# Attention heads in pairs of nine tiles with a shared short tile, GpSimd's low parts in two instructions of 288 columns

## The chip, the cores and the metric

The kernel runs on one core of one Trainium2 chip. The metric is the device time of one execution in microseconds (us); smaller is better. The median of three runs before the change is 1031.9 us.

## What is computed

Three stages follow one another; the change touches the first one only.

```python
# 1: attention, batch 4, 8 heads, 576 positions, head size 64 (32 heads in all)
scores = scale * q @ k.T
thresh = max(scores, axis=-1) - tau
scores = where(scores >= thresh, scores, -1e9)
attn = exp(scores - max); attn = attn / (sum(attn) + 1e-9)
x = attn @ v                                  # read on as 2304 tokens of 512
# 2: x = ((x @ w_a) * (x @ w_b)) @ w_out      # inner size 1536
# 3: h = x @ w_in; h * softmax(h), layer norm, gain; @ w_out   # inner size 1024
```

## The kernel before, in words

Every product is made in float32r from a high and a low part of each operand, so that one product is two or three matmuls. There is no generic scheduler: five streams are written out by hand, one for each engine and one for SyncE's DMA queue (SP), and they meet at semaphores.

**The tiles of a head.** 576 positions are four tiles of 128 rows and one of 64 (`NT` = 5, `rows(t)`). For each tile of each head:

- `scores` (TensorE, L1006 and L1007, 4 matmuls of 288 columns) makes queries by keys into the single PSUM place `s_ps`. VectorE's `score_max` (L767) takes the row maximum from it; the next `scores` waits for that.
- When a head's five maxima are there, ScalarE (`high_max`, L572) and GpSimd (`low_max`, L490) split them, VectorE turns them (`turn_max`, L775), and SP stores them to DRAM (`store_max`, L312) and loads them back as two rows of the operands `ops` (`load_max`, L317).
- `scores_t` (TensorE, L1021 and L1022, 4 matmuls) makes keys by queries with the maximum subtracted by those rows. Its PSUM places are two, so tile n waits until tile n - 2 was masked. A head's first `scores_t` waits for the loaded maxima.
- ScalarE takes the exponential (`exps`, L551) into `prob`; VectorE masks it (`mask`, L782), still reading the PSUM tile; ScalarE rounds it to the high part `p_hi` (`high_probs`, L559); GpSimd subtracts for the low part `p_lo` (`low_probs`, L482), one instruction of 576 columns. `prob`, `p_hi` and `p_lo` have five buffers each.
- `values` (TensorE, L1042) multiplies by v: three parts of two matmuls for a full tile. For the short tile GpSimd writes the low part into the free 64 rows of `p_hi`, so that two parts do. `values` trails `scores_t` by some three tiles, and the sums of a head stand in the single PSUM place `o_ps` until ScalarE's `copy_head` (L566) took them; the next head's first `values` waits for it.

**The step of a head** (`step(i, j)` on each engine, 32 of them, `ROLL` = 4 in a loop body). TensorE's slot is `scores` of a tile nine places ahead, `scores_t` of this tile, and `values`. A head takes 20 + 20 + 28 = 68 matmuls, a pair 136.

**The operands.** For each head SP loads q and k (`load_qk`), ScalarE rounds them (`high_qk`, L538), VectorE makes the low part (`low_qk`, L757), and SP *deals* both into the head's place in `ops` (four places) by six DMAs: `deal_high` L295, L296, L297 and L299 (zeros for the two rows of the maxima), `deal_low` L306 and L307. Head j + 3 is dealt at the beginning of the step of head j, ahead of `store_max` and `load_max` of head j + 1, and waits for its `low_qk`, which VectorE does in that same step.

**Other work of the stage.** For each pair of heads VectorE makes 1 / (sum + 1e-9) in two instructions (`invert`, L788 and L790), v is split (ScalarE L544, GpSimd L467), and the heads go to `xT` (L324) as ScalarE copied them. At the end VectorE's `normalize` (L796) and the first splits of the second stage's operands run between the last tiles.

Of the kernel before, what the change touches and what calls it, by code (L numbers as in the profile page):

```python
# [35 lines left out]
def build_program(nc, qkT, v_tiles, tau, w_a, w_b, w_o, w_in, w_out, g_col, eye, out):  # L36
# [19 lines left out]
    AHEAD = 3  # L56
    DEALT = 6 * 16
    ROLL = 4
    CONSTS = 5
    FIRST_OPS = 5  # L60
    LOW = 16
    SHIFT = 4
    RP = 5
# [4 lines left out]
    with outer:  # L68
# [16 lines left out]
        with ExitStack() as a:  # L85
# [6 lines left out]
            ops = sb(a, "ops", [P, 4, ROLL, S], F32R)  # L92
# [5 lines left out]
            prob = sb(a, "prob", [P, RP, S])  # L98
# [9 lines left out]
            neg_max = sb(a, "neg_max", [P, 2, NT])  # L108
# [4 lines left out]
            zeros = sb(a, "zeros", [2, S])  # L113

# [79 lines left out]
        sum_guarded = sem("sum_guarded")  # L194
# [44 lines left out]
        def rows(t):  # L239
            return P if t < NT - 1 else REST  # L240

# [22 lines left out]
        def early_tile(i, j, t):  # L264

            return (i, j + 1, t + SHIFT) if t + SHIFT < NT else (i, j + 2, t + SHIFT - NT)

# [10 lines left out]
        def _(sp):  # L278
# [9 lines left out]

            def deal_high(i, j, split=qk_lo_done):
                h, r = i * ROLL + j, j % ROLL  # L290


                sp.wait_ge(split, h + 1)
                hi, o = qk_hi[:, j % 2, :].bitcast(F32), ops[:, :, r, :].bitcast(F32)
# [4 lines left out]
                sp.dma_start(o[D:D + 2, 1, :], zeros[:, :]).then_inc(ops_in[r], 16)  # L299

            def deal_low(i, j):
                h, r = i * ROLL + j, j % ROLL
                lo, o = qk_lo[:, j % 2, :].bitcast(F32), ops[:, :, r, :].bitcast(F32)
# [3 lines left out]
                sp.dma_start(o[D:P, 2, :], lo[D:P, :]).then_inc(ops_in[r], 16)  # L307

# [5 lines left out]
            def load_max(i, j):  # L314
                h, r = i * ROLL + j, j % ROLL
                sp.wait_ge(max_out[r], 16 * (i + j // ROLL + 1))
                sp.dma_start(ops[D:D + 2, 1, r, :].bitcast(F32),  # L317
                             max_dram[h].rearrange("(s t) q -> s (t q)", s=2)[:, 0:S]).then_inc(max_in[r], 16)
# [28 lines left out]
            def for_pair(what, i, n):  # L347

                pair = i * (ROLL // PAIR) + n
                if not isinstance(pair, int) or 0 <= pair < heads // PAIR:  # L350
                    what(pair, n % 2)

            def step(i, j, deals=True, loads=True, more=True):
                first = isinstance(i, int) and i * ROLL + j == 0
                if deals:
                    deal_high(i, j + AHEAD)
                    deal_low(i, j + AHEAD)
                if more:
                    store_max(i, j + 1)
                if loads:  # L360
                    load_qk(i, j + AHEAD + 2)
                if more:
                    load_max(i, j + 1)
                if more and not (isinstance(i, int) and i * ROLL + j + 2 >= heads):
                    load_v(i, j + 2)
                if not first:
                    move_head(i, j - 1)
                if j % 2 == 0:
                    for_pair(spread_sums, i, j // 2 - 1)
                else:  # L370
                    for_pair(store_inverse, i, j // 2 - 1)
# [6 lines left out]
            sp.wait_ge(consts_set, CONSTS)  # L378
            deal_high(0, 1, qk_hi_done)
            deal_low(0, 1)  # L380
            load_qk(0, 2)
            load_v(0, 0)
            store_max(0, 0)
            load_qk(0, 3)
            load_max(0, 0)
            load_v(0, 1)
            deal_high(0, 2, qk_hi_done)
            deal_low(0, 2)
            load_qk(0, 4)
            for i in range(2):  # L390
                for j in range(ROLL):
                    step(i, j)
            with sp.Fori(2, heads // ROLL - 2) as i:
                for j in range(ROLL):
                    step(i, j)
# [7 lines left out]
            for i in (heads // ROLL - 2, heads // ROLL - 1):  # L403
                for j in range(ROLL):
                    h = i * ROLL + j
                    step(i, j, deals=(h + AHEAD < heads), loads=(h + AHEAD + 2 < heads), more=(h + 1 < heads))
                    if h == PAIR * (LAST_PAIR_OF_CHUNK_0 + 2):

                        for r in range(2):
                            sp.wait_ge(inverse_out[r], 16 * (LAST_PAIR_OF_CHUNK_0 // 2 + (1 if r == 0 else 0)))  # L410
                        load_inverse(0, inverse_first)
                    if h == heads - 3:
                        load_w(0, (0,))
                    if h == heads - 2:
                        load_w(0, (1, 2))

            last = heads // ROLL - 1
            load_w(1)
            move_head(last, ROLL - 1)
            for_pair(spread_sums, last, 1)  # L420
            load_w(2)
            for_pair(store_inverse, last, 1)
# [29 lines left out]
        def _(pool):  # L452

            jobs = [(qx[D:P, 0, :], 0.0), (qx[D:P, 1:ROLL, :], 0.0), (zeros[:, :], 0.0),
                    (v_hi[:, :, :, D:D + 1], 1.0), (v_lo[:, :, :, D:D + 1], 0.0)]
# [6 lines left out]

            def split_v(i, j):
                h = i * ROLL + j
                pool.wait_ge(v_hi_set, h + 1)
                at_least(pool, p_lo_done, NT * h)
# [789 lines left out]
```

## Time and profile before

| | |
|---|---|
| median of 3 runs | 1031.9 us (1030.5 to 1032.73) |
| the profiled execution | 1032.22 us |
| its span (first to last instruction) | 1030.4 us |
| mean granted TensorE clock | 0.995 of full speed |
| busy over the span: TensorE, VectorE, ScalarE, GpSimd | 96%, 56%, 42%, 27% |
| attention stage | from the start to about 361 us |

In the rows below, PE is TensorE, PEld its weight loads, DVE VectorE, ACT ScalarE, POOL GpSimd, SPq SyncE's DMA queue. L12 is line 12 of the kernel's file. A row of the timeline gives start, duration, engine, line, operation, what is written and read, and in brackets the idle time before it and who ended that. Matmuls are pipelined: the time from one start to the next is what a matmul costs, and the duration of each is longer than that.

### The profile page before, as it was taken

To read this page: it belongs to the slowest core of one execution; us is meant where nothing else is said; L and a number is where in the kernel's file an instruction comes from. 1 tells how busy PE (TensorE), PEld (TensorE's weight loads), DVE (VectorE), ACT (ScalarE), POOL (GpSimd) and SP (SyncE) were. 2 spreads that over 40 slices of the span, in tenths; PEclk is the share of its full clock that TensorE was granted. 3 is DMA by queue.
4 is the path that set the end of the run, shared out by engine and by line. 5 is a ranking of instruction groups with operands and counts; after the bars stand their busy time and mean duration, and the time that the engine had idled before them with its cause. 6 is when DMAs were issued, how large, how long until landed. Compare 5 with 4: busy or idle time off the path is not lost.

```text
span 1030.4 us, 16686 instructions
## 1 busy us (share of the span) xinstructions
PE 986.2 (96%) x5776; PEld 919.2 (89%) x5776; DVE 577.8 (56%) x909; ACT 431.4 (42%) x771; POOL 281.1 (27%) x252
## 2 busy tenths in 40 slices
PE   5999999999999899999999999999999999999998
PEld 4988888888888799999999999999999878888886
DVE  5888988898888854421221321221213576665564
ACT  2777777777777744311211211211213432222321
POOL 1778788778878700000000000000000000000000
PEclk9999999999999999999999999999999999999999
DMA  6556566665655253301001010000020200000000
GB/s 162 131 142 158 138 149 147 146 149 134 152 142 126 70 165 123 93 1 32 0 5 26 0 27 4 0 0 0 0 81 0 82 21 20 20 20 20 31 20 31
DMA packets 51580, 71.34 MB, mean 69 GB/s; under 512 B 14558, under 2 KB 24926, under 8 KB 51548
## 3 DMA queue, kind: packets, MB, share of 16 engines
q1 hardware_dynamic: 51548, 70.95, 26.5%
q8 instruction: 16, 0.26, 0.1%
q14 instruction: 16, 0.13, 0.0%
HBM read 33.25 MB, written 5.32 MB: 37 GB/s over the span
## 4 chain that ended last, share of the span: by engine, by line
PE 74%; DVE 8%; DMA 6%; SPq 5%; issue 5%; POOL 1%; ACT 0%; DVEq 0%; POOLq 0%; ACTq 0%
PE PS L1061 10%; PE PS L1060 10%; PE PS L1059 10%; PE PS L1123 5%; PE PS L1122 5%; PE PS L1121 5%; PE PS L1042 4%; PE PS L1180 3%; PE PS L1182 3%; PE PS L1181 3%; DMA max_dram<-max_turn 3%; PE PS L1156 3%; PE PS L1154 3%; PE PS L1155 3%; PE PS L1006 3%
## 5 line engine op out<-in xcount | busy, mean ns | idle before, releaser
L482 POOL TENSOR_TENSOR p_lo<-prob,p_hi 128x576 fp32r<-128x576 f32 x128 | 188.0, 1473 | 48.7 <-ACT p_hi L559 47.1
L1060 PE MATMUL PS<-x_lo,w_ab_rolled 128*128 128x384 f32 x576 | 192.5, 334 | 0.0
L1059 PE MATMUL PS<-x_hi,w_ab_rolled 128*128 128x384 f32 x576 | 192.5, 334 | 0.0
L1061 PE MATMUL PS<-x_hi,w_ab_rolled 128*128 128x384 f32 x576 | 192.4, 334 | 0.0
L877 DVE TENSOR_TENSOR gate<-gate,PS 128x384 f32<-128x384 f32 x72 | 39.9, 554 | 253.8 <-ACT gate L648 253.8
L648 ACT ACTIVATE gate<-PS 128x384 f32<-128x384 f32 x72 | 35.4, 492 | 269.0 <-PE PS L1061 269.0
L767 DVE TENSOR_REDUCE neg_max<-PS 128x1 f32<-128x576 f32 (+1 forms) x160 | 120.1, 751 | 44.1 <-PE PS L1007 42.3
L782 DVE SCALAR_TENSOR_TENSOR prob<-PS,neg_tau,prob 128x576 f32<-128x576 f32 (+1 forms) x160 | 127.7, 799 | 0.7 <-ACT prob L551 0.7
L559 ACT ACTIVATE p_hi<-prob 128x576 fp32r<-128x576 f32 (+1 forms) x160 | 108.7, 680 | 35.6 <-DVE prob L782 34.2
L551 ACT ACTIVATE prob<-PS 128x576 f32<-128x576 f32 (+1 forms) x160 | 103.1, 644 | 46.9 <-PE PS L1022 46.4
L519 POOL MEMSET halfpow<- 128x1 f32 x1 | 0.1, 98 | 447.0 <-PE PS L1123 447.0
L1021 PE MATMUL PS<-ops 128*128 128x288 f32 (+1 forms) x320 | 98.4, 322 | 18.8 <-DMA ops<-max_dram 14.4
L1006 PE MATMUL PS<-ops 128*128 128x288 f32 (+1 forms) x320 | 97.0, 317 | 17.0 <-DVE neg_max L767 7.1
L1061 PEld LDWEIGHTS PS<-x_hi,w_ab_rolled 128*128 128x128 f32 x576 | 108.1, 188 | 0.0
L1059 PEld LDWEIGHTS PS<-x_hi,w_ab_rolled 128*128 128x128 f32 x576 | 108.1, 188 | 0.0
L1060 PEld LDWEIGHTS PS<-x_lo,w_ab_rolled 128*128 128x128 f32 x576 | 108.1, 188 | 0.0
L1121 PE MATMUL PS<-g_hi,w_od 128*128 128x384 f32 x288 | 96.2, 334 | 0.0
L1123 PE MATMUL PS<-g_hi,w_od 128*128 128x384 f32 x288 | 96.2, 334 | 0.0
L1122 PE MATMUL PS<-g_lo,w_od 128*128 128x384 f32 x288 | 96.2, 334 | 0.0
L1007 PE MATMUL PS<-ops 128*128 128x288 f32 (+1 forms) x320 | 93.4, 305 | 0.0
L1022 PE MATMUL PS<-ops 128*128 128x288 f32 (+1 forms) x320 | 90.4, 297 | 0.0
L1021 PEld LDWEIGHTS PS<-ops 128*128 128x128 f32 (+1 forms) x320 | 57.8, 181 | 35.5 <-issue 16.3
(90 smaller groups left out, 1819.9 us busy)
## 6 DMA issues: line engine op xcount, KB each, us to landing
qk_raw<-qkT_dram SPq DMA_DIRECT2D x32, 288.0 KB, 2.9
ops<-qk_hi SPq DMA_DIRECT2D x62, 144.0 KB
ops<-qk_hi SPq DMA_DIRECT2D x31, 288.0 KB
ops<-qk_lo SPq DMA_DIRECT2D x62, 144.0 KB
v_raw<-v_tiles_dram SPq DMA_DIRECT2D x32, 160.0 KB, 2.3
xT<-head_sb SPq DMA_DIRECT2D x32, 144.0 KB, 2.5
out_dram<-o_sb SPq DMA_DIRECT2D x18, 256.0 KB, 2.0
stage<-inverse_dram SPq DMA_DIRECT2D x20, 192.0 KB, 3.9
```

The costliest lines, as they stand in the source:

```text
L482: pool.tensor_tensor(dst, prob[0:n, r, :], p_hi[0:n, r, :].bitcast(F32), ALU.subtract).then_inc(p_lo_done, 1)
L559: act.activation(p_hi[0:n, r, :], prob[0:n, r, :], ACT.Copy).then_inc(p_hi_done, 1)
L767: dve.tensor_reduce(out=neg_max[0:n, j % 2, t:t + 1], in_=ps[0:n, :, 0:HALF], axis=AX_XY, op=ALU.max, negate=True).then_inc(max_done, 1)
L782: dve.scalar_tensor_tensor(out=e, in0=ps[0:n, :, 0:HALF], scalar=neg_tau[0:n, 0:1], in1=e, op0=ALU.is_ge, op1=ALU.mult).then_inc(mask_done, 1)
L1006: pe.matmul(ps[0:n, b, 0:HALF], qq[:, r, queries], kk[:, r, cols], start=True, stop=False)
L1021: pe.matmul(ps[0:n, b, 0:HALF], kk[:, r, keys], qq[:, r, cols], start=True, stop=False)
L1059: pe.matmul(bank, w[:, 0, :], x_hi[:, k, :], start=(k == 0), stop=False)
L1060: pe.matmul(bank, w[:, 0, :], x_lo[:, k, :], start=False, stop=False)
L1061: ins = pe.matmul(bank, w[:, 1, :], x_hi[:, k, :], start=False, stop=(k == NK - 1))
L1121: pe.matmul(bank, w[:, 0, :], g_hi[:, f % 2, :], start=(f == 0), stop=False)
L1122: pe.matmul(bank, w[:, 0, :], g_lo[:, f % 2, :], start=False, stop=False)
L1123: ins = pe.matmul(bank, w[:, 1, :], g_hi[:, f % 2, :], start=False, stop=(f == NF - 1))
```

## The change

Heads go in pairs, and a pair is nine tiles in place of ten: four full tiles of the first head, one middle tile that holds the last 64 rows of the first head and the first 64 of the second (`MID` = 4, `SLOTS` = 9), and four full tiles of the second head. The operands get 64 zero columns on one side (`WIDE` = 640), so that the middle tile's `scores` and `scores_t` are the sum of both heads' products, 8 matmuls in place of 4 and 4. `values` takes three parts of the middle tile for each of the two heads, with v padded with zero rows.

The step is now that of a pair, `step(i, e)` with nine slots, and the order of every stream is written anew. `prob` has three buffers (`RAW`), `p_hi` and `p_lo` have six (`RP`). GpSimd makes a tile's low part in two instructions of 288 columns. The 1e-9 is added by ScalarE's `copy_head` (a bias), and `invert` is the reciprocal alone.

```diff
-            ops = sb(a, "ops", [P, 4, ROLL, S], F32R)
+            ops = sb(a, "ops", [P, 4, ROLL, WIDE], F32R)
-            prob = sb(a, "prob", [P, RP, S])
+            prob = sb(a, "prob", [P, RAW, S])
...
+        def early_tile(i, e, s):
+            return (*pair_at(i, e + 1), s + 1) if s + 1 < SLOTS else (*pair_at(i, e + 2), 0)
+        def operands(e, s):
+            first = (2 * e, s * P, 0)
+            second = (2 * e + 1, (s - MID) * P, REST)
+            return [first] if s < MID else [second] if s > MID else [first, second]
...
+            def deal(i, j):
+                at_least(sp, st_done, number(i - 1, j // 2, MID + 1 if j % 2 == 0 else SLOTS))
+                deal_zeros(i, j)
+                deal_high(i, j)
+                deal_low(i, j)
...
+            def step(i, e):                                  # SP
+                head(deal, i, e + 1, 1)
+                head(store_max, i, e, 1)
+                head(load_max, i, e, 1)
+                head(load_qk, i, e + 3, 0)
+                head(load_v, i, e + 1, 0)
+                head(move_head, i, e - 1, 1)
+                pair(spread_sums, i, e - 1)
+                head(deal, i, e + 2, 0)
+                head(store_max, i, e + 1, 0)
+                head(load_v, i, e + 1, 1)
+                head(load_max, i, e + 1, 0)
+                head(load_qk, i, e + 3, 1)
+                pair(store_inverse, i, e - 1)
+                head(move_head, i, e, 0)
...
+            def low_probs(i, e, s):                          # GpSimd
+                pool.wait_ge(p_hi_done, n + 1)
+                for b in range(2):
+                    cols = slice(b * HALF, (b + 1) * HALF)
+                    pool.tensor_tensor(p_lo[:, r, cols], prob[:, s % RAW, cols], p_hi[:, r, cols].bitcast(F32),
+                                       ALU.subtract).then_inc(p_lo_done, 1)
...
+            def step(i, e):                                  # ScalarE
+                for s in range(SLOTS):
+                    if s == 3 and not (isinstance(i, int) and 2 * i + e == 0):
+                        copy_head(pi, 2 * pe + 1)
+                    if s == MID and exists(ni, ne):
+                        high_max(ni, 2 * ne)
+                    if s == SLOTS - 1:
+                        copy_head(i, 2 * e)
+                        if exists(ni, ne):
+                            high_max(ni, 2 * ne + 1)
+                    exps(i, e, s)
+                    if s > 0:
+                        high_probs(i, e, s - 1)
...
+            def step(i, e):                                  # VectorE
+                for s in range(SLOTS):
+                        score_max(ei, ee, es)
+                    if s == 0:
+                        turn_max(i, 2 * e + 1)
+                    if s == 5 and exists(ni, ne):
+                        turn_max(ni, 2 * ne)
+                    if s > 0:
+                        mask(i, e, s - 1)
+                    if s == 2 and exists(mi, me):
+                        low_qk(mi, 2 * me)
+                    if s == 6 and exists(mi, me):
+                        low_qk(mi, 2 * me + 1)
+                    if s == 7 and not (isinstance(i, int) and 2 * i + e == 0):
+                        invert(*pair_at(i, e - 1))
...
+            prev = [((1, 0), (1, 1), (1, 2), (2, 0)), ((2, 1), (2, 2), (3, 0), (3, 1)),     # TensorE's values
+                    ((3, 2), (4, 0), (4, 1), (4, 2))]
+            first = {3: ((0, 0), (0, 1)), 4: ((0, 2), (1, 0)), 5: ((1, 1), (1, 2), (2, 0), (2, 1)),
+                     6: ((2, 2), (3, 0), (3, 1), (3, 2)), 7: ((4, 0), (4, 1), (4, 2))}
+            second = {8: ((0, 0), (0, 1), (0, 2))}
```

**SP's queue, the loop's steps.** Before, in the step of one head (all `ops<-qk` rows are the deal of a head three ahead, the `max_dram` rows the maxima of the next head):

```order
L295 DMA ops<-qk_hi 64x576 [waits qk_lo_done]
L296 DMA ops<-qk_hi 64x576
L297 DMA ops<-qk_hi 64x2x576
L299 DMA ops<-zeros 2x576
L306 DMA ops<-qk_lo 64x576
L307 DMA ops<-qk_lo 64x576
L312 DMA max_dram<-max_turn 4x32x32 [waits max_turned]
L282 DMA qk_raw<-qkT_dram 128x576 [waits qk_lo_done]
L317 DMA ops<-max_dram 2x576 [waits max_out3]
L287 DMA v_raw<-v_tiles_dram 128x320 [waits v_lo_set]
L324 DMA xT<-head_sb 64x576 [waits head_out]
L330 DMA sum_spread<-head_sb 128x1x9 [waits head_out]
```

With the change, from the copy of the pair's first head onwards, in the first half of the next pair's step:

```order
L364 DMA xT<-head_sb 64x576 [waits head_out]
L322 DMA ops<-zeros 2x576 [waits st_done]
L328 DMA ops<-qk_hi 64x576 [waits qk_lo_done]
L329 DMA ops<-qk_hi 64x576
L330 DMA ops<-qk_hi 64x2x576
L338 DMA ops<-qk_lo 64x576
L339 DMA ops<-qk_lo 64x576
L352 DMA max_dram<-max_turn 4x32x32 [waits max_turned]
L357 DMA ops<-max_dram 2x576 [waits max_out1]
L310 DMA qk_raw<-qkT_dram 128x576 [waits qk_lo_done]
L315 DMA v_raw<-v_tiles_dram 128x320 [waits v_lo_set]
```

The deal now waits for `st_done` (the old head in that place of `ops` has to be through `scores_t`) and stands behind the move of the head that was just copied.

**ScalarE, around the copy of a head.** Before, three tiles of a step (L551 is the exponential, L559 the high part of the tile before):

```order
L551 ACTIVATE prob<-PS 128x576 [waits p_lo_done,st_done]
L559 ACTIVATE p_hi<-prob 128x576 [waits pv_done,mask_done]
L551 ACTIVATE prob<-PS 128x576 [waits p_lo_done,st_done]
L566 ACTIVATE head_sb<-PS 65x576 [waits pv_done]
L559 ACTIVATE p_hi<-prob 128x576 [waits pv_done,mask_done]
```

With the change, slots 7 and 8 of a pair (L597 is the exponential, L604 the high part, L611 the copy of the first head):

```order
L597 ACTIVATE prob<-PS 128x576 [waits p_lo_done,st_done]
L604 ACTIVATE p_hi<-prob 128x576 [waits pv_done,mask_done]
L611 ACTIVATE head_sb<-PS,guard 65x576 [waits head_moved0,inverse_done,pv_done]
L619 ACTIVATE max_cols<-neg_max 128x5 [waits max_turned,max_done]
L597 ACTIVATE prob<-PS 128x576 [waits p_lo_done,st_done]
L604 ACTIVATE p_hi<-prob 128x576 [waits pv_done,mask_done]
```

The copy stood behind the exponential and ahead of the high part; it now stands behind the high part of tile 6, which waits for that tile's mask.

## Rows read from the trace of the kernel before

**Rows 1.** Busy time by stage: length, PE, PEld, DVE, ACT, POOL, clock, DMA share, GB/s
```profile
60.00:330.00 270.00, 252.16 (x1761) 230.57 (x1760) 238.92 (x337) 203.43 (x362) 216.62 (x182) 1.00 0.61 144
...
366.00:1030.40 664.40, 656.96 (x3554) 618.09 (x3553) 265.52 (x471) 169.80 (x307) 9.98 (x19) 1.00 0.09 31
```

**Rows 2.** Chain of waits, a stretch in which TensorE runs unbroken: start, us, what
```profile
117.35 0.13 PE PS L1006
...
118.40 0.80 PE PS L1042 x6
119.19 0.13 PE PS L1006
```

**Rows 3.** Timeline of VectorE, the first instruction of invert, once for each pair
```profile
102.34 0.90 DVE L788 TENSOR_SCALAR inverse<-sum_spread 128x9 f32<-128x9 f32 x1
...
206.92 1.07 DVE L788 TENSOR_SCALAR inverse<-sum_spread 128x9 f32<-128x9 f32 x1
```

**Rows 4.** Groups by line, 60 to 330 us: busy us, mean ns | idle before, releaser
```profile
L482 POOL TENSOR_TENSOR p_lo<-prob,p_hi 128x576 fp32r<-128x576 f32 x104 | 152.9, 1474 | 36.9 <-ACT p_hi L559 35.6
L782 DVE SCALAR_TENSOR_TENSOR prob<-PS,neg_tau,prob 128x576 f32<-128x576 f32 x104 | 83.0, 798 | 0.0
L767 DVE TENSOR_REDUCE neg_max<-PS 128x1 f32<-128x576 f32 x104 | 78.1, 751 | 23.0 <-PE PS L1007 22.8
...
L757 DVE TENSOR_TENSOR qk_lo<-qk_raw,qk_hi 128x576 fp32r<-128x576 f32 x25 | 35.4, 1415 | 0.0
...
L467 POOL TENSOR_TENSOR v_lo<-v_raw,v_hi 128x320 fp32r<-128x320 f32 x26 | 21.3, 817 | 0.0
...
L559 ACT ACTIVATE p_hi<-prob 64x576 fp32r<-64x576 f32 x26 | 17.6, 676 | 0.0
...
L566 ACT ACTIVATE head_sb<-PS 65x576 f32<-65x576 f32 x25 | 16.2, 648 | 3.5 <-PE PS L1042 2.2
...
L490 POOL TENSOR_TENSOR max_cols<-neg_max,max_cols 128x5 fp32r<-128x5 f32 x26 | 5.2, 200 | 2.2 <-POOL p_hi L482 0.3
```

**Rows 5.** Waits of TensorE, 60 to 330 us: us in total, times, longest
```profile
PE PS L1021 <- DMA ops<-max_dram: 13.1, 16, 1.3
```

**Rows 6.** Timeline of SP's queue, one head: deal, store and load of the maxima
```profile
180.78 0.48 SPq L295 DMA_DIRECT2D ops<-qk_hi  x1
...
184.07 0.60 SPq L307 DMA_DIRECT2D ops<-qk_lo  x1
184.86 0.65 SPq L312 DMA_DIRECT2D max_dram<-max_turn  x1
...
186.92 0.27 SPq L317 DMA_DIRECT2D ops<-max_dram  x1
```

**Rows 7.** Timeline of TensorE, the first scores_t of the next head
```profile
189.23 0.40 PE L1021 MATMUL PS<-ops 128*128 128x288 f32 x1 [0.66 <-DMA ops<-max_dram]
```

**Rows 8.** Timeline of GpSimd and VectorE, two encounters in a pair
```profile
101.78 2.94 POOL L482 TENSOR_TENSOR p_lo<-prob,p_hi 128x576 fp32r<-128x576 f32 x2 [0.75 <-ACT p_hi L559]
105.70 1.54 POOL L482 TENSOR_TENSOR p_lo<-prob,p_hi 128x576 fp32r<-128x576 f32 x1 [0.99 <-ACT p_hi L559]
...
106.33 1.53 DVE L757 TENSOR_TENSOR qk_lo<-qk_raw,qk_hi 128x576 fp32r<-128x576 f32 x1
```

**Rows 9.** Timeline of VectorE near the start, GpSimd idle
```profile
19.62 0.76 DVE L757 TENSOR_TENSOR qk_lo<-qk_raw,qk_hi 128x576 fp32r<-128x576 f32 x1
```

**Rows 10.** Timeline of TensorE and VectorE, one slot
```profile
180.15 0.30 PE L1006 MATMUL PS<-ops 128*128 128x288 f32 x1
...
180.88 0.76 DVE L767 TENSOR_REDUCE neg_max<-PS 128x1 f32<-128x576 f32 x1
...
181.56 0.81 DVE L782 SCALAR_TENSOR_TENSOR prob<-PS,neg_tau,prob 128x576 f32<-128x576 f32 x1
```

**Rows 11.** Chain of waits, the deal and the maxima on their way
```profile
20.94 2.50 DMA ops<-qk_lo
...
132.71 2.71 DMA max_dram<-max_turn
```

**Rows 12.** DMA issues of the page: KB each, median us to landing
```profile
stage<-inverse_dram SPq DMA_DIRECT2D x20, 192.0 KB, 3.9
```

**Rows 13.** Timeline of SP near the end of the stage
```profile
325.45 2.66 SPq L344 DMA_DIRECT2D inverse_first<-inverse_dram  x4
```

More of the change, by code:

```diff
@@ L345, in load_inverse, with head, pair @@
                                      cols.to_broadcast([D, NK, CH // PIECES])).then_inc(inverse_in, 16)
[L347 to L371, printed above, removed]
+            def head(what, i, e, side):
+                i, e = pair_at(i, e)
+                if exists(i, e):
+                    what(i, 2 * e + side)
+            def pair(what, i, e):
+                i, e = pair_at(i, e)
+                if exists(i, e):
+                    what(2 * i + e, e)
+            def step(i, e):
[13 more added lines that the diff above has]
+                head(move_head, i, e, 0)
             load_qk(0, 0)
@@ L401, in load_w @@
                     sp.dma_start(stage[:, s, :], (w_a, w_b, w_o)[s][f]).then_inc(w_raw_in[s], 16)
[L403 to L415, printed above, removed]
-            last = heads // ROLL - 1
+            last = heads // ROLL - 1
+            step(last - 1, 0)
+            step(last - 1, 1)
+            for r in range(2):
+                sp.wait_ge(inverse_out[r], 16 * (LAST_PAIR_OF_CHUNK_0 // 2 + (1 if r == 0 else 0)))
+            load_inverse(0, inverse_first)
+            step(last, 0)
+            load_w(0)
+            step(last, 1)
             load_w(1)
             move_head(last, ROLL - 1)
-            for_pair(spread_sums, last, 1)
+            spread_sums(PAIRS - 1, 1)
             load_w(2)
-            for_pair(store_inverse, last, 1)
+            store_inverse(PAIRS - 1, 1)
             for f in range(3, NF):
@@ L516, in _ @@
-            low_probs(last, ROLL - 1, NT - 1)
+            for e in range(2):
+                step(last, e)
+            low_probs(last, 1, SLOTS - 1)
             pool.wait_ge(y_done, NCH * NF)
@@ L886, in _ @@
                 if f == 0:
-                    for_pair(invert, last, 1)
+                    invert(last, 1)
                 if f + 2 < NF:
@@ L1025, in values, with product @@
-            def values(i, j, *parts):
-                h = i * ROLL + j
+            def product(ps, e, s, weights, moving, done):
+                parts = operands(e, s)
+                for b in range(2):
+                    for n, (r, tile, whole) in enumerate(parts):
+                        own = slice(tile, tile + P)
+                        cols = slice(whole + b * HALF, whole + (b + 1) * HALF)
+                        pe.matmul(ps[:, b, 0:HALF], weights[0][:, r, own], moving[0][:, r, cols],
+                                  start=(n == 0), stop=False)
+                        ins = pe.matmul(ps[:, b, 0:HALF], weights[1][:, r, own], moving[1][:, r, cols],
+                                        start=False, stop=(n == len(parts) - 1))
+                ins.then_inc(done, 1)
@@ L1037, in values @@
                     elif part == 0:
[L1038 to L1039 removed]
+                        pe.wait_ge(p_hi_done, n + 1)
                     v, p = v_lo if part == 1 else v_hi, p_lo if part == 2 else p_hi
                     for b in range(2):
[L1042 to L1043 removed]
@@ L1044, in values @@
-                    if part == last:
+                        ins = pe.matmul(o_ps[0:D + 1, b, 0:HALF], v[:, side, t, :], p[:, r, b * HALF:(b + 1) * HALF],
+                                        start=(t == 0 and part == 0), stop=(t == NT - 1 and part == 2))
+                    if part == 2:
                         ins.then_inc(pv_done, 1)
```

484 lines of the change are left out of this document (235 added, 249 removed).

## The prediction

> **What bounds the kernel now.** First the busy time by stage [rows 1]: from 366 us on TensorE is busy for 657 of 664 us, and the change touches nothing there, so all of it is decided in the attention stage. There, from 60 to 330 us, TensorE is busy 252 of 270 us and VectorE 239. That busy TensorE is flattered by pipelining, so I took its pace from the chain of waits: 14 matmuls take from 117.35 to 119.19 us, 0.1315 us each [rows 2]. A pair of heads (136 matmuls) is thus 17.9 us of TensorE at full pace. The real period of a pair is (206.92 - 102.34) / 5 = 20.9 us, by the instruction that comes once in each [rows 3]. So 3.0 us of each pair are stalls, and there are 16 pairs.
>
> Where they come from: the waits of TensorE name the loaded maxima, 13.1 us in 13 pairs, 1.0 us a pair [rows 5]. SP's queue shows why. It takes the deal of a head first, and that waits for VectorE's low part of q and k; the six issues last from 180.78 to 184.67 us, then come the store, the load at 186.92 us, and TensorE's first tile at 189.23 us, 0.66 us late [rows 6, 7]. The other 2.0 us are VectorE's: its group rows give 5 x (0.751 + 0.798) + 1.415 and more for a head, some 18.4 us busy in each 20.9 us [rows 1, 4], so whatever it does beside maxima and masks makes the next mask late, and with it TensorE's next scores_t.
>
> One of those extras costs more than its work. The low part of q and k takes 0.76 us where GpSimd is idle [rows 9], but 1.415 us on average in the steady stretch [rows 4]. At 106.33 us it starts while a GpSimd subtraction runs until 107.24, and it ends at 107.86, 0.62 us behind it [rows 8]. The nine-element addition of invert takes 0.90 us, and ends at 103.24 us, just where the first of two GpSimd instructions (101.78 us, 2.94 us for the two) must end [rows 3, 8]. So VectorE stands until the running GpSimd instruction is over.
>
> **The change, part by part.** I walk one pair from its slot 0, at time 0, with the new order of the streams.
>
> *TensorE.* scores and scores_t stay at 40 + 40 matmuls a pair (the middle tile has 8 in place of 4 + 4); values goes from 56 to 60. So 140 x 0.1315 = **18.4 us, +0.5 us** a pair. Slots 0 to 6 hold 16 matmuls each (2.10 us), 7 and 8 hold 14 (1.84 us).
>
> *VectorE, ScalarE, GpSimd.* One tile in ten goes. A maximum and a mask follow each other by 0.68 us and some 0.73 us [rows 10], so VectorE loses 1.4 us a pair, and 0.9 us for the addition that invert no longer makes. It comes from 18.4 to about 16 us, of which the waits for GpSimd, below, take another 0.9. ScalarE loses 1.3 us. VectorE is no longer as long as TensorE.
>
> *GpSimd's halves.* No row shows 288 columns. The nearest are 320 columns at 817 ns and 576 at 1474 ns [rows 4]; through these two 288 would be 735 ns, and with the 200 ns of the five-column row [rows 4] as a fixed part, 920 ns is the upper end. I take 0.75 us, near the 320-column row, so a tile stays at 1.5 us and a pair is 9 x 1.5 + 2 x 0.82 + 2 x 0.2 = 15.5 us of 20. At 0.92 us it would be 18.6 us, still under the period, and the low part of a tile would be there 0.35 us later, before its matmuls: nothing in the sum, and one end of the range. By the Trainium skill (GPSIMD Engine Reference, Elementwise — side-by-side cycle accounting) an elementwise subtraction takes about 2.6 cycles an element; that is an estimate of 0.62 us for 288 columns without the dispatch, and with what the 576-column row has above that rule, 0.18 us, 0.80 us: a little above my value, and the sum stays.
>
> *The wait for GpSimd.* VectorE now waits at most for a half, 0.75 us, in place of 1.47. Its low part ends 0.62 us behind the half's end: 0.62 to 1.4 us, and by the phases of the walk 0.8 to 0.95 us in place of 1.42. The Trainium skill (SBUF — State Buffer, Who interferes with whom) calls this an exclusive lock that whoever starts first holds for the whole instruction. The trace agrees, with the 0.62 us above; the rule leaves open whether VectorE gets in between two halves that stand back to back. The row does: the addition came through at 103.24 us between two instructions of the same line [rows 8].
>
> *Stalls that stay.* (a) Slot 2: mask 1 ends its turn at 4.20 + 0.73 + 0.68 + 0.73 = 6.3 us and the low part runs to 7.1. The middle tile's scores (8 matmuls) are done at 7.55, its maximum and mask 2 end at 9.05, and scores_t of slot 4 wanted it at 8.93. With the restart of TensorE (a second matmul 0.1 us late) **0.3 us**. (b) Slot 6: the low part ends at about 15.9 us, 0.2 us behind the point where slot 7's maximum could start. Mask 6 ends at about 17.45 us; only then comes ScalarE's high part of tile 6 (0.6 us), and only then the copy of the first head (0.65 us) [rows 4], which ends at 18.7. TensorE's values of slot 8 need `o_ps` at about 17.9 us. **0.8 us** of wait and restart. In the order before, the copy stood ahead of the high part. (c) The deals. That of the first head may begin when scores_t of slot 4 is done, at 10.4 us, and must have landed for slot 8's scores, some 50 matmuls or 6.5 us later. Six issues 3.9 us [rows 6], and 2.5 us to landing [rows 11] are 6.4 us. That of the second head begins behind move_head, 0.3 us ahead of slot 0, and is wanted at slot 3's scores: 6.6 us for the same 6.4. Both just fit; I take **0.25 us** together. (d) Restarts and small waits elsewhere **0.25 us**. Sum 1.6 us.
>
> *The maxima.* For the second head the store is issued at 3.6 us (turned in slot 0, dealt first), the load 2.1 us later [rows 6], and TensorE can use it 2.3 us after that [rows 6, 7], at 8.0 us; it wants it at 9. For the first head, 18.9 against 20.2 us. With the slower store of 2.71 us [rows 11] it still fits. So the 1.0 us goes, and next late are the deals and the copy.
>
> The period is then 18.4 + 1.6 = **20.0 us against 20.9**, -0.9 us a pair. At 13 pairs, the first and the last ones left out, that is -11.7 us.
>
> *The ends.* At the start the maxima of the first head come later (nine tiles' order, and a deal ahead of the store): +0.5 us. The four loads of the inverse (2.66 us of issue) [rows 13] now stand ahead of a deal with no slack: +2 us. In the last pair, without scores, GpSimd sets the pace, and one tile of 1.5 us is gone: -1.5 us. Together +1 us. Sum -10.7 us: 1032.2 - 10.7 = **1021.5 us** for an execution like the profiled one. The median of the runs shown, 1031.9 us, lies 0.3 us below that one, within their spread, so I leave the number.
>
> **The rivals.** *The deals come too late (slower).* The places of `ops` are all in use, so a deal can't start before the old head is through. If the deals land 3.9 us after issue, as the loads of the inverse do [rows 12], each is 1.4 us late: 1.5 us of stall at slot 3, and 1.5 at slot 8, where it swallows (b). The period is 18.4 + 3.0 + 0.3 + 0.25 = 21.95 us, +1.05 us a pair: 1032.2 + 13.7 + 1 = about **1047 us**. It decides from the point where both are late by 0.9 us; at 0.9 us the gain is gone. For it: the slack is 0.1 and 0.2 us, and TensorE's loss there makes the next deal later too. Against: the row at the start shows 2.5 us with an equal load around it. *The halves don't help (no change).* If GpSimd keeps its hold over both halves, the low parts take 1.4 us again, +0.45 us twice a pair: 20.9 us, **1033 us**. Against it stands the addition that came through. *The copy is no wait (faster still).* If the masks run ahead of my walk, because VectorE has 4 us a pair to spare, (a) and (b) shrink to 0.2 us and the period is 18.4 + 0.7 = 19.1 us: -1.8 x 13 + 1, **1010 us**. For it: the walk puts every delay in its worst phase. Against: the copy behind a high part is 0.65 us by the rows alone.
>
> **How the numbers follow.** My forecast 0.55, too late deals 0.17, no change 0.1, faster still 0.18. The forecast case reaches from 1015 (small stalls half as large) to 1028 us (GpSimd's halves at 0.92 us, ends 3 us dearer). The range of 1006 to 1036 us takes in the faster case and the milder half of the slower one, and leaves out some 0.15. A measurement of this kernel can tell about 0.2%, 2 us, from no change. Faster by more than that: 0.55 + 0.18 and a little of the others, 0.75; within it 0.09; slower 0.16.
>
> **What would show it.** Right: a period of about 20 us between two reciprocals; no wait of scores_t for the maxima; VectorE's low part at 0.9 to 1.1 us; GpSimd's halves near 0.75 us; TensorE waiting for `head_sb` once in a pair, by some 0.7 us. Wrong: waits of scores for `ops<-qk_lo` of over 0.5 us each (deals too late), or low parts still at 1.4 us. The forecast fails if the stalls of a pair are over 2.4 us or under 1 us.

## The result, and the profile after

The changed kernel takes **1055.2 us** (median of 4 runs, 1054.3 to 1058.3) against 1032.0: a ratio of 1.023, 95% interval 1.021 to 1.026. It is slower by 23 us where 1021.5 us, some 10 us less, was forecast, and lies outside the range of 1006 to 1036 us. The profiled execution has a span of 1053.8 us against 1030.4.

Where the 23.4 us stand is read from one instruction that each pair has once, the reciprocal of invert. In the timeline of VectorE it comes for the first pair and, eleven pairs later, here:

```profile
67.42 0.20 DVE L842 RECIPROCAL inverse<-sum_spread 128x9 f32<-128x9 f32 x1
...
312.63 0.19 DVE L842 RECIPROCAL inverse<-sum_spread 128x9 f32<-128x9 f32 x1
```

That is a period of (312.63 - 67.42) / 11 = **22.3 us**, where the kernel before had 20.9 [rows 3] and the forecast 20.0. Eleven periods are 15 us. The first reciprocal is also 6.4 us later than the first instruction of invert for that pair in the kernel before (60.99 us), and 5.6 us later than its reciprocal (61.85 us), so up to there some 6 us were lost and not 0.5; the last pairs lost the rest, some 2 us. The stages behind are as they were.

The busy time by stage, columns as in [rows 1], of the changed kernel:

```profile
60.00:330.00 270.00, 243.91 (x1707) 230.62 (x1707) 195.10 (x281) 180.34 (x317) 201.68 (x268) 0.97 0.55 137
```

Every engine is less busy than in [rows 1]; only the weight loads are as they were. VectorE, which had 239 of 270 us, has 195, and 16.1 us a pair where it had 18.5: it did lose the work that the change takes from it. No engine is short of time here; the pair is a chain of waits. TensorE's waits and those ahead of them, from 60 to 330 us (who waited for whom, us in total, times, longest):

```profile
PE PS L1059 <- DVE neg_max L822: 17.1, 12, 1.5
DVE qk_lo L813 <- ACT qk_hi L584: 15.9, 12, 1.3
...
ACT prob L597 <- POOL p_lo L525: 10.0, 12, 1.1
PE PS L1096 <- issue: 7.8, 12, 0.7
...
PE PS L1059 <- DMA ops<-qk_lo: 0.8, 2, 0.6
```

The wait for the loaded maxima [rows 5] is gone, as forecast. Two others come once in each pair. The smaller, L1096, is the values of slot 8 behind the copy of the head, 0.65 us each, as forecast. The larger is new: TensorE stands 1.4 us for a maximum, and VectorE stands 1.3 us ahead of that, for `qk_hi`. The timeline of ScalarE, VectorE and TensorE shows that place in one pair:

```profile
129.52 0.69 ACT L604 ACTIVATE p_hi<-prob 128x576 fp32r<-128x576 f32 x1 [0.25 <-DVE prob L836]
130.11 0.67 ACT L584 ACTIVATE qk_hi<-qk_raw 128x576 fp32r<-128x576 f32 x1
...
128.68 0.81 DVE L836 SCALAR_TENSOR_TENSOR prob<-PS,neg_tau,prob 128x576 f32<-128x576 f32 x1
130.81 1.35 DVE L813 TENSOR_TENSOR qk_lo<-qk_raw,qk_hi 128x576 fp32r<-128x576 f32 x1 [1.33 <-ACT qk_hi L584]
132.08 0.74 DVE L822 TENSOR_REDUCE neg_max<-PS 128x1 f32<-128x576 f32 x1
...
132.88 0.40 PE L1059 MATMUL PS<-ops 128*128 128x288 f32 x1 [1.47 <-DVE neg_max L822]
```

VectorE is through mask 5 at 129.49 us and next in its stream is the low part of the second head's q and k, slot 6. Its high part stands in slot 6 of ScalarE too, *behind* the high part of tile 5, and that starts only with mask 5 at 129.52. So mask 5, `p_hi`, `qk_hi`, `qk_lo` and the maximum of slot 7 run one after another, and TensorE's scores of slot 8 wait for the last. For the first head the high part is in slot 1 and the low part in slot 2, and the trace shows no wait there: of the 24 low parts in this stretch, 12 waited for `qk_hi`.

One wait in the list is new and has no experiment of its own: ScalarE's exponential stands 10.0 us in all for GpSimd's low parts, since `prob` has three buffers and not five. In e1, below, it is 13.8 us and in e4 3.4 us; no run gives `prob` its buffers back, so what this costs, if anything, is not shown.

The prices of single instructions, 60 to 330 us, columns as in [rows 4]:

```profile
L525 POOL TENSOR_TENSOR p_lo<-prob,p_hi 128x288 fp32r<-128x288 f32 x219 | 180.2, 843 | 68.3 <-ACT p_hi L604 67.1
L813 DVE TENSOR_TENSOR qk_lo<-qk_raw,qk_hi 128x576 fp32r<-128x576 f32 x24 | 30.8, 1283 | 15.9 <-ACT qk_hi L584 15.9
```

And the deal, in the chain of waits of the changed kernel: from the copy at 112.31 us over the move (113.05 us) and the deal's issues, 113.83 us on, to TensorE's scores at 120.57 us, in slot 3 of the next pair.

```profile
112.31 0.73 ACT head_sb L611
...
113.83 0.66 SPq L322
...
117.14 3.39 DMA ops<-qk_lo
```

The last transfer of a deal lands 3.39 us after its issue begins, not 2.5 us. The whole deal lasts 6.7 us here, from 113.83 to 120.53 us.

One thing more is in the row of the stage: the granted clock is 0.97, where it was 1.00. The clock fell to its lower level, 1.2 GHz, four times in those 270 us, each time behind the long wait of slot 8. The four periods in which it did are 22.8 to 23.1 us, the seven others 21.8 to 21.9 with one of 22.3: about 1 us each. In the rows of such a spell (135 to 138 us) eleven matmuls start 0.24 us apart in place of 0.13, which is 1.2 us. Not all of that need be the clock's: the same four periods are 0.4 to 0.9 us longer than their neighbours in e1 and e7, below, at full clock.

### The profile page after: what moved, and what is told of

It is laid out like the page before. It is cut to its first block, busy times and chain, and to the rows that moved or that the text cites. A ratio compares the mean times of both kernels' runs of the same rounds, so it can differ in the third digit from the quotient of the medians.

```text
span 1053.8 us, 16904 instructions
## 1 busy us (share of the span) xinstructions
PE 994.3 (94%) x5840; PEld 935.4 (89%) x5840; DVE 536.8 (51%) x862; ACT 416.4 (40%) x739; POOL 284.0 (27%) x386
## 4 chain that ended last, share of the span: by engine, by line
PE 81%; issue 7%; DVE 4%; DMA 3%; SPq 3%; ACT 2%; POOL 1%; DVEq 0%; ACTq 0%; POOLq 0%
PE PS L1113 10%; PE PS L1115 9%; PE PS L1114 9%; PE PS L1096 8%; PE PS L1059 7%; PE PS L1061 6%; PE PS L1178 5%; PE PS L1180 5%; PE PS L1179 5%; PE PS L1237 3%; PE PS L1239 3%; PE PS L1238 3%; PE PS L1213 3%; PE PS L1211 3%; PE PS L1212 3%
## 5 line engine op out<-in xcount | busy, mean ns | idle before, releaser
L525 POOL TENSOR_TENSOR p_lo<-prob,p_hi 128x288 fp32r<-128x288 f32 x288 | 239.9, 854 | 87.1 <-ACT p_hi L604 85.5
L1059 PE MATMUL PS<-ops 128*128 128x288 f32 x640 | 190.6, 318 | 39.6 <-DVE neg_max L822 23.7
L1061 PE MATMUL PS<-ops 128*128 128x288 f32 x640 | 182.6, 305 | 0.0
L1059 PEld LDWEIGHTS PS<-ops 128*128 128x128 f32 x640 | 126.9, 198 | 55.0 <-DVE neg_max L822 29.5
L822 DVE TENSOR_REDUCE neg_max<-PS 128x1 f32<-128x576 f32 x144 | 108.8, 756 | 84.8 <-PE PS L1061 83.5
L1061 PEld LDWEIGHTS PS<-ops 128*128 128x128 f32 x640 | 127.3, 199 | 0.0
L604 ACT ACTIVATE p_hi<-prob 128x576 fp32r<-128x576 f32 x144 | 98.3, 683 | 62.2 <-DVE prob L836 58.8
L597 ACT ACTIVATE prob<-PS 128x576 f32<-128x576 f32 x144 | 93.2, 648 | 60.4 <-PE PS L1061 48.6
L836 DVE SCALAR_TENSOR_TENSOR prob<-PS,neg_tau,prob 128x576 f32<-128x576 f32 x144 | 115.3, 801 | 3.0 <-ACT prob L597 2.9
L1096 PE MATMUL PS<-p_hi,v_hi 128*65 128x288 f32 x320 | 70.0, 301 | 11.0 <-issue 10.9
```

The source lines that it names most:

```text
L525: pool.tensor_tensor(p_lo[:, r, cols], prob[:, s % RAW, cols], p_hi[:, r, cols].bitcast(F32), ALU.subtract).then_inc(p_lo_done, 1)
L822: dve.tensor_reduce(out=neg_max[:, e, s:s + 1], in_=ps[:, :, 0:HALF], axis=AX_XY, op=ALU.max, negate=True).then_inc(max_done, 1)
L836: dve.scalar_tensor_tensor(out=p, in0=ps[:, :, 0:HALF], scalar=neg_tau[:, 0:1], in1=p, op0=ALU.is_ge, op1=ALU.mult).then_inc(mask_done, 1)
L1059: pe.matmul(ps[:, b, 0:HALF], weights[0][:, r, own], moving[0][:, r, cols], start=(n == 0), stop=False)
L1061: ins = pe.matmul(ps[:, b, 0:HALF], weights[1][:, r, own], moving[1][:, r, cols], start=False, stop=(n == len(parts) - 1))
L1096: ins = pe.matmul(o_ps[0:D + 1, b, 0:HALF], v[:, side, t, :], p[:, r, b * HALF:(b + 1) * HALF], start=(t == 0 and part == 0), stop=(t == N ...
```

## The experiments

**Theory 1**, after the result: the order in slot 6 costs the time. Rivals: GpSimd's two short instructions (theory 2), or the copy of the head behind the high part (theory 3). Four kernels tell them apart. Each ratio below is to the kernel before as it was timed beside that run: 1033.5 us beside e1 to e4, 1032.3 beside b1 to b4, 1031.8 beside e5, e7, e8 and b5. Where kernels of different groups are compared, the ratios say more than the times. Periods are averages over the 11 or 12 first ones of the profiled execution.

**e1, the second head's high part one slot earlier on ScalarE**

```diff
-                    if s == 6 and exists(mi, me):
+                    if s == 5 and exists(mi, me):
                         high_qk(mi, 2 * me + 1)
```

> ScalarE rounds the second head's q and k (qk_hi) in slot 5 in place of slot 6; all else as in the change. Theory 1 (the order: VectorE's low part of slot 6 waits for a high part that ScalarE reaches only behind mask 5 and its high part, and TensorE's scores of slot 8 wait behind it, 1.5 us a pair): that wait is gone, the period falls from 22.3 to about 20.3 us, the spells of half clock in the steady stretch go too, and the time is 1026 to 1031 us. Theory 2 (GpSimd's halves, 1.57 us a tile against 1.47, make every high-to-low chain late): the wait moves elsewhere, the period stays above 21.5 us, 1045 us or more. Theory 3 (the copy behind the high part is what counts): under 0.3 us a pair are won, 1050 us.

Measured: 1034.3 us (1032.7 to 1035.9), ratio to the kernel before 1.000 (0.999 to 1.002). One digit gives back 21 of the 23 us, by the ratios all of them. The period is 20.6 us, VectorE's wait for `qk_hi` is gone from the waits, and the clock in the steady stretch is back at 0.99: it falls only once, behind one wait of 4.0 us at 323 us. Theories 2 and 3 had 1045 us or more. It stops 3 us short of what theory 1 gave, and the waits of TensorE show one that has grown, for the deals; 4.0 of the 8.3 us are that single wait at 323 us:

```profile
PE PS L1059 <- DMA ops<-qk_lo: 8.3, 9, 4.0
```

**e2, the low part of a tile in one instruction of 576 columns**

```diff
-                for b in range(2):
-                    cols = slice(b * HALF, (b + 1) * HALF)
-                    pool.tensor_tensor(p_lo[:, r, cols], prob[:, s % RAW, cols], ...).then_inc(p_lo_done, 1)
+                pool.tensor_tensor(p_lo[:, r, :], prob[:, s % RAW, :], ...).then_inc(p_lo_done, 2)
```

> The change with GpSimd's low part of a tile in one instruction of 576 columns again. Theory 1 (the order): nothing of the 1.5 us wait goes; VectorE's low part waits up to 1.43 us for GpSimd in place of 0.8, so the period grows by 0.2 to 0.4 us, 1057 to 1061 us. Theory 2 (the halves cost the time): the tile's low part is 0.1 us shorter, ScalarE's exponential of slot 6 no longer waits for it, and the time falls to under 1048 us.

Measured: 1069.3 us, ratio 1.035 (1.033 to 1.038). Without the halves the change is 14 us slower still (13 us by the ratios), so they are its good part. Theory 1 had the direction, but with 1061 us at most missed the size, and two views tell where it is. VectorE and GpSimd, slot 6 of a pair:

```profile
137.77 1.84 DVE L811 TENSOR_TENSOR qk_lo<-qk_raw,qk_hi 128x576 fp32r<-128x576 f32 x1 [1.33 <-ACT qk_hi L582]
...
137.59 1.41 POOL L523 TENSOR_TENSOR p_lo<-prob,p_hi 128x576 fp32r<-128x576 f32 x1
```

GpSimd's instruction is over at 139.00 us and VectorE's at 139.61, again 0.61 us later, now in the worst phase: 1.84 us where it was 1.35, and all of it lies in the chain of slot 6: TensorE's wait for the maximum is 2.0 us where it was 1.4. The clock also falls more often, and its mean is 0.94 in the same 270 us; how the 14 us divide between the two is not shown.

**e3, the copy of the first head ahead of the high part of tile 6**

```diff
-                    if s == SLOTS - 1:
-                        copy_head(i, 2 * e)
-                        if exists(ni, ne):
-                            high_max(ni, 2 * ne + 1)
+                    if s == SLOTS - 1 and exists(ni, ne):
+                        high_max(ni, 2 * ne + 1)
                     exps(i, e, s)
+                    if s == 7:
+                        copy_head(i, 2 * e)
```

> ScalarE copies the pair's first head ahead of the high part of tile 6 in place of behind it. Theory 1: TensorE's wait of 0.8 us in the values of slot 8 goes, the 1.5 us wait for the maximum in the same slot stays: period 21.5 us, about 1043 us. Theory 3 (the copy is what counts): the deals behind the copy start earlier too, both waits shrink, under 1036 us. If the values were held by something else than the copy: 1055 us.

Measured: 1045.7 us, ratio 1.013 (1.011 to 1.015). The period is 21.4 us, the wait in the values is gone, the one for the maximum stays. Theory 1 is right to 3 us: copy and order are two separate waits. The 9.4 us are more than the copy's wait alone, since the four spells of half clock went too (the granted clock is 1.00), while the waits for the deals rose from 3.8 to 12.1 us (TensorE's row and its weight loads' together).

**e4, e1 and e3 together**

> Both moves at once: qk_hi of the second head in slot 5, the copy of the first head ahead of the high part of tile 6. If the two waits are separate (theory 1), the gains add: period about 19.5 us, 1015 to 1020 us, under the kernel before. If removing one only uncovers the deals (the wait of scores for ops<-qk_lo, 0.3 us a pair now), the period stops at 20.2 us, 1025 us. Theory 2 (halves): over 1040 us.

Measured: 1032.0 us (1029.8 to 1035.0), ratio 0.9986 (0.997 to 1.000). The gains do not add: behind e1, the copy is worth 2 us, not 9. That is the second branch of the expectation, and stronger than it said: 1032 us where it had 1025. Of TensorE's waits, 60 to 330 us:

```profile
PE PS L1059 <- DMA ops<-qk_lo: 15.6, 15, 4.2
```

So the deals are what holds a pair once the order is mended. They start when the old head is through scores_t and need 6.7 us: 3.3 us until the last of the six issues begins, and 3.4 us from there to landing (one took 3.8). One of the 15 waits, 4.2 us, is the deal behind the four loads of the inverse; the others are 0.9 us a pair.

**e5, those loads behind the maxima and not ahead of the deal (on e4)**

```diff
                 head(load_v, i, e + 1, 0)
+                if inverse:
...
+                    load_inverse(0, inverse_first)
...
-            load_inverse(0, inverse_first)
-            step(last, 0)
+            step(last, 0, True)
```

> The version with both moves (qk_hi in slot 5, copy ahead of the high part), and the four loads of the inverse behind the maxima of the second head and not ahead of a deal. Theory: TensorE's single wait of 4.2 us for ops<-qk_lo near 320 us goes: 3 to 4 us less than the version with both moves, 1028 us. Rival (the loads only make the next transfers late): no change, 1031 to 1033 us.

Measured: 1024.5 us, ratio 0.994 (0.992 to 0.996). The wait of 4.2 us is gone; 7.5 us were won against e4 by the times, 4.7 us by the ratios, and 3 to 4 were expected. The traces show what stands beside the wait. In e4 the clock fell behind it (0.50 of full speed from 320 to 325 us, 0.83 from 325 to 330), in e5 it stayed at full, and the period with the wait is 18.9 us where it was 25.1: 6.2 us. Another 1.4 us of the profiled executions stands at the start, where e4, whose code is the same there, has the clock at 0.81 and 0.85 from 30 to 40 us and e5 at 1.00. The rest is a period 0.1 us shorter.

**e8, five DMAs in each deal (on e4)**

```diff
-    DEALT = 6 * 16
+    DEALT = 5 * 16
-                deal_zeros(i, j)
```

> The version with both moves without the DMA of zeros in each deal (the maxima of the head before stay in those two rows while scores is made, so the maxima come out shifted): five issues in place of six. Theory (the deals now bound the pair: they wait until the old head is through scores_t and need 6.4 us): the two waits of a pair shrink by up to 0.67 us each, the period falls by 0.7 to 1.1 us to 19.5 us: 1018 to 1022 us. Rival (VectorE or GpSimd is next at once): 1029 us.

This kernel leaves the zeros out, so the row maxima of the head before stand in those two rows and its result is not that of the reference; it only prices the deals. Measured: 1024.3 us, ratio 0.993 (0.991 to 0.995), 7.7 us under e4 by the times and 5.6 us by the ratios, with a period of 19.8 us against 20.4. The direction is as the theory of the deals had it, and a shift of 0.67 us in two places gave 0.6 us a pair; the forecast of 0.7 to 1.1 was high.

**e7, the deal ahead of the move in SP's queue, and one low part earlier at the start (on e5)**

```diff
                 head(deal, i, e + 1, 1)
+                head(move_head, i, e - 1, 0)
                 head(store_max, i, e, 1)
...
-                head(move_head, i, e, 0)
...
+            low_qk(0, 3)
             score_max(0, 1, 0, first_ps[SLOTS % 3])
...
-            low_qk(0, 3)
             last = heads // ROLL - 1
```

> As the run with the inverse's loads moved, and besides: the first head's move to xT stands behind the next deal in SP's queue (in all pairs), and VectorE makes the low part of head 3 one maximum earlier, before the loop. Theory: the deal of the second head starts up to 0.6 us earlier, the wait of scores for ops<-qk_lo falls from 1.2 to about 0.8 us a pair, and the first deal of the loop comes 2 us earlier: 1020 to 1023 us. Rival (the wait for st_done, not the queue, holds the deals): only the start is won, 1026 us.

Measured: **1016.9 us** (1016.8 to 1017.1), ratio 0.986 (0.984 to 0.988). It is faster than both kernels, and 3 us under what the theory gave. The period is 19.8 us against 20.3 in e5, and TensorE's waits for the deals fell from 9.6 us in e5 to 4.8 us (10 times, 0.8 us at the longest), with TensorE busy in the steady stretch for 260.6 of 270 us, at full clock. The first reciprocal comes 1.3 us earlier than in e5, most of the rest of the 7.6 us is the period. So the queue did hold the deals, against the rival. The two edits were not timed apart.

**Parts alone, on the kernel before.** Three edits, each by itself, say what single parts are worth in the order that stood. (In b1 the waits that count GpSimd's instructions count two for each tile.)

**b1, GpSimd's halves alone**

```diff
-                pool.tensor_tensor(dst, prob[0:n, r, :], p_hi[0:n, r, :].bitcast(F32), ...
+                for b in range(2):
+                    cols = slice(b * HALF, (b + 1) * HALF)
+                    pool.tensor_tensor(dst[:, cols], prob[0:n, r, cols], p_hi[0:n, r, cols].bitcast(F32), ...
```

> The kernel before with GpSimd's low part of every tile in two instructions of 288 columns, nothing else. Theory 1 (VectorE waits only for the running GpSimd instruction): its low part of q and k falls from 1.42 to about 1.0 us and the addition of invert by 0.3 us, deal and store of the maxima begin 0.4 us earlier in each head, the period of a pair falls by 0.6 to 0.9 us: 1018 to 1023 us. Theory 2 (two instructions only cost): a tile takes 1.57 us in place of 1.47 and nothing is won: 1031 to 1035 us.

Measured: 1023.4 us (1021.5 to 1027.4), ratio 0.990 (0.987 to 0.993): theory 1 again, at its edge (0.4 us above its 1023). VectorE's low part fell by a third:

```profile
L759 DVE TENSOR_TENSOR qk_lo<-qk_raw,qk_hi 128x576 fp32r<-128x576 f32 x25 | 23.9, 956 | 0.0
```

**b2, the 1e-9 as a bias of the copy, and b3, the store of the maxima ahead of the last two DMAs of the deal**

```diff
-                dve.tensor_scalar(inverse[:, r, :], sum_spread[:, r, :], 1e-9, None, ALU.add)...
-                dve.reciprocal(inverse[:, r, :], inverse[:, r, :])...
+                dve.reciprocal(inverse[:, r, :], sum_spread[:, r, :])...
```

> The kernel before with 1e-9 added by ScalarE's copy of a head as a bias, and invert the reciprocal alone. Theory 1: the pair's second head has 0.9 us less on VectorE, whose stalls of about 0.5 us there go: 1023 to 1027 us. Rival (the wait for the maxima takes it up): 1030 to 1032 us.

```diff
                 if deals:
                     deal_high(i, j + AHEAD)
-                    deal_low(i, j + AHEAD)
                 if more:
                     store_max(i, j + 1)
+                if deals:
+                    deal_low(i, j + AHEAD)
```

> The kernel before with the store of the maxima issued ahead of the last two of the six DMAs of the deal. Theory: the store goes out 1.3 us earlier, the wait of 1.0 us a pair for the loaded maxima goes, 0.7 to 1.0 us a pair: 1016 to 1021 us. Rival (VectorE's masks are next at once): 0.3 us a pair, 1027 us.

Measured: b2 1028.4 us, ratio 0.996 (0.995 to 0.998); b3 1029.1 us, ratio 0.996 (0.995 to 0.998). b2 lies between its two cases. b3 came out near the rival's time, but not by its mechanism: of 13.1 us of waits for the loaded maxima [rows 5] 9.8 us are left, and those 3.3 us are what was won. A store 1.3 us earlier did not bring the maxima back 1 us earlier. The chain of waits shows where the lead goes, here for the same head in the kernel before and in b3:

```profile
156.12 1.68 DMA ops<-max_dram
```

```profile
154.77 2.25 DMA ops<-max_dram
```

The load of the maxima is issued 6.2 us after the deal begins in the kernel before and 5.5 us in b3, and then takes 2.2 to 2.6 us (once 3.5) where it took 1.4 to 2.2 (in the rows of the chains, 60 to 330 us). So most of the lead is lost in the load itself. In b3 its issue comes 0.5 to 0.6 us behind that of the load of q and k, in the kernel before 1.2 to 1.9 us; that it waits for the large transfer ahead is likely, but not shown.

**b4, all three, and b5, halves and guard**

> The kernel before with all three: halves, guard as a bias, store ahead of the last two DMAs of the deal; heads stay single, with five tiles each. If the three gains add: period 18.9 us, 1000 to 1005 us. If they overlap, as they all shorten the same loop from VectorE's low part to the next mask: period 19.4 us, 1008 to 1013 us. If the halves cost: over 1018 us.

> The kernel before with halves and guard, the store left behind the deal. Taken apart the halves gave 9 us and the guard 4; with the store ahead of the two low DMAs all three gave 6. If moving the store is what cost (the deal lands later, GpSimd is full): 1018 to 1021 us. If halves and guard take from the same stalls: 1023 to 1026 us.

Measured: b4 1026.2 us (1025.1 to 1026.6), b5 1024.7 us (1023.2 to 1027.0), against 1023.4 of the halves alone. Neither adds to b1, and b4 missed all its cases. Moving the store is not what cost, since b5 without it is no better than b1. Two things stand out in the traces. TensorE's wait for the loaded maxima is not shorter with the halves, 13.1 us before [rows 5] and now in b1

```profile
PE PS L1023 <- DMA ops<-max_dram: 14.6, 18, 2.5
```

with 15.9 us in b4 and 14.2 in b5: it is still the largest of TensorE's own. And GpSimd has little time left. The busy time of b1:

```profile
60.00:330.00 270.00, 251.88 (x1790) 236.65 (x1788) 228.46 (x346) 208.72 (x368) 252.89 (x317) 0.99 0.62 146
```

GpSimd is busy for 252.9 us, VectorE for 228; before they had 216.6 and 238.9 [rows 1]. In b4 GpSimd has 257.4. So taking more from VectorE gives nothing, and the way of the maxima (deal, store, load) or GpSimd can be the reason; neither was tried by itself. The profiled execution of b1 is its slowest, 1027.4 us: near 94 us it has one wait of 2.5 us and a fall of the clock behind it.

## Why the prediction was wrong

- **The step that failed is stall (b), slot 6.** The walk let VectorE's low part start right behind mask 5 and asked only whether GpSimd was in its way. It did not ask whether its input was there. ScalarE makes it in the same slot, behind a high part that needs that same mask. "The low part ends at about 15.9 us" should have been some 1.3 us later, and the maximum of slot 7 with it. e1 is the proof: the input one slot earlier, and 21 us come back. The walk had this low part 0.2 us late, and the sum had nothing for it. It cost 1.7 us a pair (22.3 against 20.6 us in e1); by its rows it is 1.4 us of wait, 0.3 of restart and some 0.4 of half clock.
- **The copy was right as a wait.** 0.8 us were forecast for the values of slot 8; they wait 0.65 us and a restart. Its price is less sure: e3 won 9.4 us, 0.9 us a pair, but with the four spells of half clock in it, and behind e1 the same edit won 2 us.
- **The deals were sized too low.** "2.5 us to landing" was taken from the chain near the start; in the steady stretch most take 3.3 to 3.5 us. A slip hid a part of it: the walk's 6.4 us has the last issue (0.6 us) both in the 3.9 us of issues and in the 2.5 us, and its own rows give 5.8. The deals take 6.7 us, 0.3 more than the 6.4 that "just fit", with a slack of 0.1 and 0.2 us. In place of 0.25 us, TensorE waits 0.9 us a pair for them in e4, the inverse's left out. The rival with this mechanism had 3.9 us to landing and 3.0 us a pair, so it was too high. And it is not what made the change slow: in the changed kernel TensorE waits only 3.8 us for deals in 12 pairs, since slot 6 had made TensorE late already (0.8 us by TensorE's row, 3.0 us by its weight loads').
- **GpSimd's halves.** Each is 0.81 us by its median in the steady stretch (0.79 at the least) and 0.84 by its mean, not 0.75. The estimate from the Trainium skill (GPSIMD Engine Reference, Elementwise — side-by-side cycle accounting) was 0.80 us, with 0.18 us as what the 576-column row has above the rule. The row shown, a mean of 1.474 us [rows 4], leaves 0.23 and gives 0.85; the 0.18 belongs to the median, 1.43 us. Median against median and mean against mean, the estimate agrees with the trace within 0.01 us, and came closer than the line through two rows. No run shows that the 0.06 us changed the time.
- **What the halves are for was right in kind**, and stands on e2 and b1: VectorE's low part ends 0.61 us behind the running GpSimd instruction, whatever its length, and 9 us (old order) or 14 us (new order, clock included) hang on it. In the changed kernel it is still 1.28 us on average, not 0.95: behind the late `qk_hi` it meets the first half of a tile that has just begun.
- **VectorE's 2.3 us less hold:** it is busy 16.1 us a pair in the changed kernel, where it was 18.5. **TensorE's 18.4 us** were not timed by themselves; the matmuls do start 0.13 us apart. e7's period of 19.8 us lies close to the walk's 20.0, but by luck: e7 lacks the copy's 0.8 us, and has more for the deals than the walk gave them.
- **The start** was put at +0.5 us, and some 6 us were lost up to the first reciprocal. 4.0 of them are slot 6 again, in the first two pairs: e1 has that reciprocal at 63.42 us. The rest is the first deal of the loop. It is issued at 26.15 us and stands behind a load that waits for the low part of head 3; in the kernel before it went out at 22.2 us. TensorE waits 2.2 us for it at 32.99 us, and in e7, which takes it forward, that wait is gone. (An earlier wait for `ops<-qk_lo`, 2.3 us, was there before too, with 2.7.)
- **The inverse's loads** were put at +2 us and cost a wait of 4.2 us in the kernel with the order mended, and 6.2 us with the clock that fell behind it.

## What to carry to other kernels

When an order is written out by hand over five queues, go through each wait once with the question on which queue its producer stands and what stands ahead of it there. A producer in the same slot as its consumer, behind something the consumer's queue makes, turns two queues into one; a price of the instruction alone doesn't show it. When a chain of waits is mended, the next is near: here the order hid the deals, and the deals hid most of what the copy was worth. And cut the long instructions of the engine that another engine stands behind, as long as the first one has the room.

## What the runs showed of the hardware

- VectorE's subtraction of two SBUF operands of 576 columns ends 0.61 to 0.62 us behind the GpSimd instruction that is running. With halves too: at 130.75 us a half of 0.80 us began in the changed kernel, and VectorE's low part ended at 132.16. The Trainium skill (SBUF — State Buffer, Who interferes with whom) has this as an exclusive lock for the whole instruction; the runs agree, and add that VectorE gets in between two GpSimd instructions of one tile: with halves its average is 0.96 us in b1, under the 1.42 of [rows 4]. The other side pays: the second half of that tile, begun at 131.50 us while VectorE was in, took 1.30 us in place of 0.81.
- TensorE's clock fell to its lower level, 1.2 GHz, in 4 of 12 pairs of the changed kernel, just behind slot 8, in which TensorE stood for 1.5 us and then again for 0.7; in the other 8 pairs the same two waits left it at 2.4 GHz. In e3 the 1.5 us wait came in each pair as before, but without the second one, and the granted clock stayed at 2.4 GHz through the whole stretch; in e1 the second came without the first, and it stayed there too until one wait of 4.0 us. In e2 the first was 2.0 us long, with the second behind it, and the mean clock was 0.94. Single waits were followed by a fall at 2.5 us (b1) and 4.2 us (e4). Each fall of the changed kernel cost about 1 us, so two waits close together can cost more than their sum.
- The last DMA of a deal landed 3.3 to 3.5 us after its issue began in most rows of the chains of waits of the changed kernels' steady stretch, and 3.8 to 4.2 us in some; near the start of the kernel before it took 2.5 us.
